# Fused attention and two Strassen-Winograd MLPs on one core: block results, their whole operands and the weight ring laid out anew

**Trace summary.** One profiled execution on the slowest core, in us unless ns is written; L12 is line 12 of the kernel. 1 busy time (PEld: TensorE's weight loads), 2 busy tenths in 40 slices (PEclk: granted clock), 3 DMA queues, 4 the chain that ended last, 5 costly groups with the idle time before them and its releaser, 6 DMA issues. The chain is left out here.

```text
span 1061.0 us, 13998 instructions
## 1 busy us (share of the span) xinstructions
PE 999.6 (94%) x4668; PEld 826.2 (78%) x4668; DVE 737.2 (69%) x956; ACT 536.5 (51%) x936; POOL 620.6 (58%) x568
## 2 busy tenths in 40 slices
PE   7999888989999998999999978999998999999998
PEld 4555444548898887998999867999987899899987
DVE  4877679997757487875258778476569687337765
ACT  5888776953434364543445444344354554444531
POOL 4443446697998365764556554665645566556633
PEclk9999999999999999999999999999999999999999
DMA  5788788865765242333633376433332333543336
GB/s 170 248 289 279 257 279 254 267 217 184 218 194 164 67 123 85 117 108 99 206 108 110 90 256 213 127 106 110 105 100 78 112 105 97 176 145 112 106 120 207
DMA packets 123285, 170.00 MB, mean 160 GB/s; under 512 B 14160, under 2 KB 120144, under 8 KB 123216
## 3 DMA queue, kind: packets, MB, share of 16 engines
q1 hardware_dynamic: 123216, 169.13, 51.7%
HBM read 131.73 MB, written 37.36 MB: 159 GB/s over the span
## 5 line engine op out<-in xcount | busy, mean ns | idle before, releaser
L522 POOL TENSOR_TENSOR w_lo<-whole,w_hi 128x384 fp32r<-128x384 f32 x420 | 471.9, 1140 | 312.5 <-ACT w_hi L660 311.9
L609 PE MATMUL acc<-a_hi,w_hi 128*128 128x448 f32 x882 | 325.5, 369 | 10.7 <-POOL w_lo L522 5.4
L660 ACT ACTIVATE w_hi<-whole 128x384 fp32r<-128x384 f32 x420 | 214.4, 519 | 229.8 <-DMA whole<-s_store 157.7
L609 PE MATMUL acc<-a_hi,w_lo 128*128 128x448 f32 x882 | 322.8, 366 | 0.0
L609 PE MATMUL acc<-a_lo,w_hi 128*128 128x448 f32 x882 | 322.8, 366 | 0.0
L609 PEld LDWEIGHTS acc<-a_hi,w_hi 128*128 128x128 f32 x882 | 166.1, 188 | 32.6 <-issue 10.3
L609 PEld LDWEIGHTS acc<-a_hi,w_lo 128*128 128x128 f32 x882 | 166.1, 188 | 13.4
L609 PEld LDWEIGHTS acc<-a_lo,w_hi 128*128 128x128 f32 x882 | 166.1, 188 | 12.8
L609 PE MATMUL acc<-b_hi,w_hi 128*128 128x448 f32 x378 | 143.9, 381 | 23.7 <-POOL w_lo L522 10.6
L494 POOL TENSOR_TENSOR raw_w<-raw_w 128x384 f32<-128x384 f32 x96 | 101.0, 1054 | 99.6 <-DMA raw_w<-w_in 93.9
L561 PE MATMUL acc<-prob,v_one 128*128 128x448 f32 (+1 forms) x384 | 143.9, 565 | 7.5 <-DMA v_one<-v_in 7.3
(11 more groups left out here) (65 smaller groups left out, 940.4 us busy)
## 6 DMA issues: line engine op xcount, KB each, us to landing
whole<-s_store SPq DMA_DIRECT2D x240, 192.0 KB, 2.4
whole<-w_in SPq DMA_DIRECT2D x180, 192.0 KB, 2.4
raw_w<-w_in SPq DMA_DIRECT2D x24, 768.0 KB, 7.2
s_store<-raw_w SPq DMA_DIRECT2D x24, 768.0 KB, 8.7
qk_raw<-qk_in SPq DMA_DIRECT2D x24, 480.0 KB, 5.8
part_store<-sig SPq DMA_DIRECT2D x24, 224.0 KB, 2.9
sig<-part_store SPq DMA_DIRECT2D x24, 224.0 KB, 3.8
out<-sig SPq DMA_DIRECT2D x24, 224.0 KB, 2.3
```

Source lines behind the costliest of these rows:

```text
L522: nc.gpsimd.tensor_tensor(w_lo[:, n % RING, :], whole[:, n % RING, :], w_hi[:, n % RING, :].bitcast(F32), ALU.subtract).then_inc(w_lo_done, 1)
L609: last = nc.tensor.matmul(bank(q, BANK_OF[i]), w[:, n % RING, cols], m[:, i, c, :], start=(i < 4 and c == 0 and t == 0), stop=(c == KCH - ...
L660: nc.scalar.activation(w_hi[:, n % RING, :], whole[:, n % RING, :], ACT.Copy).then_inc(w_hi_done, 1)
```

**Starting point.**

| | us |
|---|---|
| median of three runs | 1064.49 |
| lowest and highest | 1063.9, 1066.39 |
| the profiled execution, its own time | 1062.95 |
| its span in the trace | 1061.0 |
| TensorE busy (94% of the span) | 999.6 |
| VectorE busy (69%) | 737.2 |
| GpSimd busy (58%) | 620.6 |
| ScalarE busy (51%) | 536.5 |

**Computes.**

```python
def reference(q, k, v, cap, moe_w1, moe_w2, moe_w3, moe_w_out, moe2_w_gate, moe2_w_val, moe2_w_out):
    # q, k, v: (4, 12, 448, 64) f32
    scores = (q @ k.transpose(0, 1, 3, 2)) / sqrt(64)
    scores = cap * tanh(scores / cap)
    attn = exp(scores - scores.max(-1, keepdims=True))
    attn = attn / (attn.sum(-1, keepdims=True) + 1e-09)
    x = (attn @ v).transpose(0, 2, 1, 3).reshape(1792, 768)
    # MLP 1, all weights 768 x 768
    h = maximum(maximum(x @ moe_w1, x @ moe_w2), x @ moe_w3)
    x2 = h @ moe_w_out
    # MLP 2, hidden width 1536
    g = x2 @ moe2_w_gate
    return (g / (1 + exp(-g)) * (x2 @ moe2_w_val)) @ moe2_w_out
```

**Patch.**

`blk` is gone. The f32 blocks and differences now stand where the low part will be written (`a_whole` lies on `a_lo`, `b_whole` on `b_lo`), B12 in the place of T3 and T2 in the place of T4, and the low part is made in place; T4 can thus be formed only after T2's low part. The waits of `block_free` go. All three chunks of x (EARLY = KCH) are differenced, cast and split during attention, a block at a time: casts by ScalarE between its exponentials, in place of VectorE's two wide casts, and low parts by GpSimd. The later x, with its differences made by VectorE during attention, is stored as seven blocks per chunk, each chunk with one DMA. It is loaded and split while the last three quads of the first super run. The freed room gives a ring of 14 weight tiles with casts 10 ahead, and three V buffers in place of two; raw weight buffers go from four to three. Ten weight tiles are cast and split within attention. In each quad VectorE's low parts are spread otherwise, and ScalarE's casts of the last two operands of an event move from the end of its quad to the start of the next, the first of them behind `take_p1`.

```diff
-EARLY = 2
-RING = 10
-AHEAD = 8
-FIRST_HI = 9
-RAWS = 4
+EARLY = KCH
+RING = 14
+AHEAD = 10
+FIRST_HI = AHEAD
+NV = 3
+RAWS = 3
+B12_AT = J_T3
+T2_AT = J_T4
+LO_ORDER = (J_T2, J_B11, J_T1, J_T3, J_B22, J_B21, J_T4)
+X_SPLIT = {}
+for _c in range(KCH):
+    for _n, _late in enumerate((0, 1, 2, 2, 3, 3, 4)):
+        X_SPLIT.setdefault(min(LATER + 4 * _c + 2 + _late, ALL_PAIRS), []).append((_c, _n))
+X_LOADS = {(K_OUT21, 0): (0, 0), (K_OUT21, 2): (0, 1), ...}
+X_CASTS = {(K_OUT21, 5): 1, (K_OUT21, 6): 2}
...
-        x_store = nc.dram_tensor("x_store", (KCH, 4, P, SEQ), F32, kind="Internal").ap()
+        x_store = nc.dram_tensor("x_store", (KCH, PROD, P, SEQ), F32, kind="Internal").ap()
+        x_later = at(top[0], "x_later", [P, PROD, KCH, SEQ])
         a_hi = sb("a_hi", [P, PROD, KCH, SEQ], F32R)
+        a_whole = at(top[0], "a_whole", [P, PROD, KCH, SEQ])
         a_lo = sb("a_lo", [P, PROD, KCH, SEQ], F32R)
 ...
-        blk = sb("blk", [P, 8, SEQ])
 ...
             for g in range(ALL_PAIRS):
-                if 1 <= g and g + 1 < ALL_PAIRS:
-                    load_v(g + 1)
                 if g + 2 < ALL_PAIRS:
+                    load_v(g + 2)
                     load_qk(g + 2)
 ...
-                if 2 <= g < LATER + 2:
-                    store_x(g - 2)
-                if g >= 2:
-                    store_sum(g - 2)
+                if g in (5, 9, 13):
+                    store_x((g - 5) // 4)
+                if g >= 1:
+                    store_sum(g - 1)
 ... gpsimd
                 early_sums(g)
-                if g >= LATER + 4 and g % 4 == 0 and (g - LATER) // 4 <= EARLY:
-                    early_lo((g - LATER) // 4 - 1)
+                if 0 <= g - LO_FROM < FIRST_HI:
+                    weights_lo(g - LO_FROM)
+                for e, n in X_SPLIT.get(g, ()):
+                    x_lo(e, n)
 ... scalar
+                if c >= 2 and g in X_SPLIT and c - 2 < len(X_SPLIT[g]):
+                    operand_hi(*X_SPLIT[g][c - 2])
 ...
+                    if q > 0 and event_of(q - 1) is not None and i < 2:
+                        operand_hi(event_of(q - 1), 5 + i)
-                        elif i == 6:
-                            for n in range(5, PROD):
-                                operand_hi(e, n)
+                    for _ in range(X_CASTS.get((q, i), 0)):
+                        operand_hi(*loaded.pop(0))
 ... vector
-                nc.vector.tensor_copy(a_hi[:, :, e, :], blk[:, 0:PROD, :]).then_inc(x_hi_done, 1)
 ...
+            def difference(e, which):
 ...
+                else:
+                    dve.wait_ge(*block_ready(e, J_B21))
+                    if e < EARLY:
+                        dve.wait_ge(x_lo_done, PROD * e + X_ORDER.index(J_T2) + 1)
+                    else:
+                        dve.wait_ge(op_lo_done, ready(J_T2, e))
+                    nc.vector.tensor_tensor(t4, b21, t2, ALU.subtract).then_inc(done, 1)
```

More of the change, by code:

```diff
@@ L67 @@
 LATER = ALL_PAIRS // 2
[L68 removed]
+SLOT_OF = (J_B11, B12_AT, J_B22, J_B21)
 STEPS = CH * ALL_PAIRS
@@ L76 @@
 V_ONE = V_MIXED + P + HEAD_DIM
-RING_FROM = 6
-HI_FROM = 18
-RAWS = 4
+NV = 3
+RING_FROM = 4
+HI_FROM = 6
+LO_FROM = 7
+RAWS = 3
 EARLY_SUMS = ALL_PAIRS
@@ L125, in event_of, with hi_order, lo_order, differences_of @@
         return KCH * (STAGES * s + (ST_GV0, ST_GV1)[n]) + g
-    if kind == "out" and s + 1 < SUPER:
-        return KCH * STAGES * (s + 1) + g
-    return None
+    return None
+X_LOADS = {(K_OUT21, 0): (0, 0), (K_OUT21, 2): (0, 1), (K_OUT21, 4): (1, 0),
+           (K_OUT21 + 1, 0): (1, 1), (K_OUT21 + 1, 2): (2, 0), (K_OUT21 + 1, 4): (2, 1)}
+X_CASTS = {(K_OUT21, 5): 1, (K_OUT21, 6): 2}
+X_CASTS.update({(K_OUT21 + 1, i): 1 + i % 2 for i in range(PROD)})
+X_CASTS.update({(K_OUT21 + 2, i): 1 + int(i < 1) for i in range(PROD)})
+def hi_order(e):
+    return X_ORDER if e // KCH % STAGES == ST_X else HI_ORDER
+def lo_order(e):
+    return X_ORDER if e // KCH % STAGES == ST_X else LO_ORDER
+def differences_of(e):
+    return e - KCH * (1 + e // (KCH * STAGES))
 def build(nc, w_in, qk_in, v_in, cap_in, out):
@@ L195, in build @@
         qk_loaded = [sem(f"qk_loaded{i}") for i in range(2)]
-        v_loaded = [sem(f"v_loaded{i}") for i in range(2)]
+        v_loaded = [sem(f"v_loaded{i}") for i in range(NV)]
         qk_hi_done = sem("qk_hi_done")
@@ L205, in build @@
         norm_done = sem("norm_done")
-        x_stored = [sem(f"x_stored{i}") for i in range(4)]
+        x_stored = [sem(f"x_stored{c}") for c in range(KCH)]
+        later_t_done = sem("later_t_done")
         x_t_done = sem("x_t_done")
-        x_hi_done = sem("x_hi_done")
         x_lo_done = sem("x_lo_done")
@@ L237, in build @@
         out_stored = [sem(f"out_stored{i}") for i in range(4)]
-        x_loaded = [sem(f"x_loaded{i}") for i in range(4)]
+        x_loaded = [[sem(f"x_loaded{c}_{i}") for i in range(2)] for c in range(KCH)]
         t_done = sem("t_done")
@@ L265, in operands, with whole_at, whole_operand @@
             return (b_hi, b_lo) if stage % STAGES in (ST_H, ST_GV0, ST_GV1) else (a_hi, a_lo)
+        def whole_at(e, place):
+            stage, c = divmod(e, KCH)
+            return (b_whole if stage % STAGES in (ST_H, ST_GV0, ST_GV1) else a_whole)[:, place, c, :]
+        def whole_operand(e, j):
+            return whole_at(e, T2_AT if j == J_T2 and e // KCH != STAGES else j)
         def c11_taken(q):
@@ L281, in c11_taken, with block_ready @@
             return out_done, 4 * part_index(q) + 2
-        def block_ready(e, slot):
+        def block_ready(e, place):
             stage, c = divmod(e, KCH)
             s, kind = divmod(stage, STAGES)
-            if kind == ST_X and s == 0:
-                return norm_done, LATER + 4 * c + SLOT_OF.index(slot) + 1
             if kind == ST_X:
-                return x_loaded[SLOT_OF.index(slot)], 16 * (c + 1)
-            order = (J_B22, J_B11, J_B12, J_B21).index(slot) + 1
+                assert s == 0
+                return norm_done, LATER + 4 * c + SLOT_OF.index(place) + 1
+            order = (J_B22, J_B11, B12_AT, J_B21).index(place) + 1
             if kind == ST_H:
@@ L296, in block_ready, with operand_made @@
                 return {J_B22: (c22_done, q + 1), J_B11: (x2_first, s * KCH + c + 1),
-                        J_B12: (c12_done, q + 1), J_B21: (c21_done, q + 1)}[slot]
+                        B12_AT: (c12_done, q + 1), J_B21: (c21_done, q + 1)}[place]
             f = kind - ST_GV0
             return valued, 4 * ((2 * s + f) * KCH + c) + order
[L301 to L305, removed]
+        def operand_made(e, j):
+            stage, c = divmod(e, KCH)
+            if stage == STAGES:
+                return x_loaded[c][int(j >= 4)], 16
+            if j in (J_T1, J_T2, J_T3, J_T4):
+                order = (J_T1, J_T2, J_T3, J_T4).index(j) + 1
+                return (x_t_done, 4 * e + order) if e < EARLY else (t_done, 4 * differences_of(e) + order)
+            return block_ready(e, j)
         def ready(j, e):
-            return PROD * (e - EARLY) + SPLIT_ORDER.index(j) + 1
+            return PROD * (e - EARLY) + lo_order(e).index(j) + 1
         block = ctx.enter_context(nc.Block())
@@ L353, in store_late, with store_x @@
                                  late_block(i, n)).then_inc(late_stored[i % LATE_RAWS], 16)
[L355 to L358, removed]
+            def store_x(c):
+                sp.wait_ge(later_t_done, 4 * (c + 1))
+                sp.dma_start(x_store[c, :, :, :].rearrange("n p f -> p n f"),
+                             x_later[:, :, c, :]).then_inc(x_stored[c], 16)
             def load_weights(n):
@@ L414, in load_part, with load_x @@
                 sp.dma_start(sig[:, slot, :], part_store[n, slot, :, :]).then_inc(part_loaded[slot], 16)
[L416 to L422, removed]
+            def load_x(c, half):
+                some = slice(0, 4) if half == 0 else slice(4, PROD)
+                sp.dma_start(a_whole[:, some, c, :],
+                             x_store[c, some, :, :].rearrange("n p f -> p n f")).then_inc(x_loaded[c][half], 16)
             sp.dma_start(cap[:, :], cap_in).then_inc(cap_loaded, 16)
@@ L438, in _ @@
                     load_raw(g + 1)
-                if 2 <= g < LATER + 2:
-                    store_x(g - 2)
-                if g >= 2:
-                    store_sum(g - 2)
-            for g in range(ALL_PAIRS, ALL_PAIRS + 2):
-                store_sum(g - 2)
+                if g in (5, 9, 13):
+                    store_x((g - 5) // 4)
+                if g >= 1:
+                    store_sum(g - 1)
+            store_sum(ALL_PAIRS - 1)
             sp.wait_ge(value_done, STEPS)
@@ L449, in _ @@
             load_late(0)
-            for i in range(4):
-                sp.wait_ge(x_stored[i], 16 * KCH)
+            for c in range(KCH):
+                sp.wait_ge(x_stored[c], 16)
             for q in range(ALL_QUADS):
@@ L472, in _ @@
                         load_part(q, 2)
```

(193 more changed lines are left out.)

77 lines of the change are left out of this document (30 added, 47 removed).

**After the run.** The kernel now needs 2.8% less time.

| | before | after |
|---|---|---|
| median, us (four runs each) | 1064.20 | 1033.99 |
| lowest and highest | 1060.7, 1066.39 | 1031.2, 1036.05 |
| the profiled execution: its time, its span | 1062.95, 1061.0 | 1036.05, 1034.3 |
| TensorE busy, idle in the span | 999.6, 61.4 | 992.4, 41.9 |
| mean granted clock | 0.988 | 0.996 |

The ratio is 0.9718, with a 95% interval of 0.9692 to 0.9744: 30 us less by the medians, 26.7 by the spans. The spans split into 19.5 us less TensorE idle time and 7.2 us less busy time for the same 4668 matmuls.

What follows compares the result with a forecast made beforehand. TensorE, busy 999.6 of 1061.0 us, was taken to bound the kernel, with its idle time and slow clock to be won: 9 + 4 + 9 + 5 = 27 us, so about 1037 us, range 1020 to 1053 us.

Steps and rivals of the forecast that it cites:

- Stage starts, 9 us: In the MLPs, 16.0 us of TensorE waits for weights' low parts in 12 stops; casts 10 ahead would win 9 us.
- waits for the late chunk: In the MLPs, some of the won 16.0 us of waits for low parts would turn into these; 9 us counted won.
- Attention, 9 us: Later half of attention: less waiting for q and k (8.1 us) and V (7.3 us), VectorE soon the bound; 9 us won.
- its end, 4 us: End of attention: 1.8 us of issue, a stop for the next low part and the slow-clock stretch go, 4 us.
- The wait for q and k: Later half of attention: TensorE waits 8.1 us for their split, behind VectorE's early operands; part of 9 us won there.
- the twelve differences of the later x: Later half of attention: VectorE gets these added at about 1.4 us each, while two casts of 3.42 us leave it.
- The third V buffer: Later half of attention: should remove most of V's 7.3 us wait, though the DMA engines get 2 MB more.
- Between the supers, 5 us: Between the supers: blocked ScalarE and VectorE cost TensorE time, clock sinks to 0.91; loading x with differences ready saves 5 us.
- The way to the other side: VectorE falls behind, T4 waits for T2's low part at stage starts: about 35 us new stops, 1072 us; slower 0.09.

**Why the prediction was right, and where its reasons were not.**

The forecast of 1037 us, faster, came from four terms: 9 us in attention, 4 at its end, 9 at stage starts, 5 between the supers. The kernel took 1033.99 us, 0.9718 of before. The main cause is where weight casts stand in ScalarE's queue when a stage starts. Before, they stood behind the casts of the operands B21 and T4, which wait for VectorE, and TensorE stopped up to 1.8 us for the weight's low part, 16.0 us in all, with slow matmuls behind several of the stops (55 of the MLPs' matmuls in before lasted over 0.48 us, 16 after). Casting weights nine products ahead in the old kernel, nothing else, gave 1048.9 us against 1065.0. In the new kernel, with weights cast eight ahead again and B21 and T4 cast in their old place, ahead of the weight, the time was 1066.5 us against 1062.1 of the old one beside it. By the spans that is 29.1 us over the new kernel. It is more than the MLPs had won (18.1 us), while attention's gain stayed: without either remedy the new MLPs are 10.9 us slower than the old ones.

Term by term the span of the profiled executions fell by 10.7 us at stage starts where 9 were forecast, by 9.1 between the supers where 5 were, and by 7.1 for attention and its end where 13 were. That the sum comes out at 27 is in part luck: attention missed by 6 us what the others gave over.

**Stage starts, 9 us.** The largest wait was picked rightly and the net is near. The stages of three quads (out1, part, out), the one between the supers left out, take 17.8 us less, and the max and gate/val stages behind the first max give 7.1 us back, which leaves 10.7. The step that failed is the reason, "with casts 10 ahead": with 8 ahead in the new kernel the time is 1032.3 us and no stop for a weight's low part comes back. The moved casts of B21 and T4, which the prediction didn't weigh, do the same work. Each remedy was enough where it stood alone, the distance in the old kernel and the moved casts in the new one; with neither, the stops are there. A distance of 10 with the casts in their old place has no run.

**What is given back.** The prediction expected waits for the late chunk. Most of it came as waits for VectorE's sums: `sig` from 1.1 to 6.7 us, in eleven stops of up to 0.6, and `u` from 6.4 to 11.3. The old kernel with nine ahead has 4.9 us for `sig` too, so the new places aren't needed for it. The new kernel with both cast remedies undone has 7.3 us in spite of its 20.2 us of stops, so TensorE arriving sooner doesn't explain all of it either. What does is open.

**Attention, 9 us, and its end, 4 us.** Together 8.8 us came up to the first MLP matmul, and 1.7 went back in the stage behind it, 7.1 in place of 13. The wait for q and k, which was to shrink, rose from 14.7 to 15.6 us in the whole run. It did shrink in the later half: from 135 to 240 us TensorE waited 8.1 us for it in before, in two waits of up to 5.1, and in the kernel after

```profile
PE acc L595 <- DVE qk_lo L815: 4.5, 4, 1.5
```

In the earlier half it grew. From 6 to 100 us it was 6.6 us in before, all of it at the start, and in the kernel after

```profile
PE acc L595 <- DVE qk_lo L815: 8.6, 3, 6.8
```

From 100 to 135 us it was nothing and is 2.6 us. The prediction placed the twelve differences of the later x in the later half; the kernel makes them in the first twelve pairs, as the later x comes first. It also priced a difference at 1.4 us, by a row of one at 244 us, behind attention; in the kernel after the twelve took 0.6 to 1.4 us, 0.9 in the mean, and the eight of before's attention 0.62. The first twelve pairs took 1.9 us longer, the last twelve 8.8 less.

The third V buffer, taken for most of 7.3 us, is worth about 1 us at most: with two buffers TensorE waits 3.0 us for V and 4.2 less for q and k. Two wide VectorE casts put back as dead load cost 2.4 us of the 6.8 they last, 3.8 by the ratios. Of what is left, 1.8 us is the stop at attention's end, which did go; some 3 us of attention's gain have no experiment behind them. The lumps of four differences and a wide cast in one run, the order of SyncE's queue and the blocks' places remain as candidates.

In place of the stop at the end a new one of 3.1 us came at 276 us, where VectorE makes the next stage's first low parts while GpSimd is still busy with weights. (It is 1.8 us with weights cast 8 ahead, and 1.1 with both cast remedies undone.) The kernel after, VectorE and then TensorE:

```profile
276.56 2.23 DVE L873 TENSOR_TENSOR b_lo<-b_whole,b_hi 128x448 fp32r<-128x448 f32 x2
...
278.71 0.61 DVE L972 TENSOR_TENSOR u<-acc,u 128x448 f32<-128x448 f32 x1
```

```profile
279.38 0.74 PE L659 MATMUL acc<-a_hi,w_hi 128*128 128x448 f32 x1 [3.10 <-DVE u L972]
```

The sum `u` stands behind two low parts in VectorE's queue, and TensorE stands behind `u`. The next stretch shows what it costs on top, a clock of 0.50 for 5 us:

```profile
280.00:285.00 5.00, 5.00 (x15) 4.44 (x14) 3.41 (x5) 0.00 (x0) 5.00 (x5) 0.50 0.13 39
```

**Between the supers, 5 us.** The mechanism is borne out, its size was off: 9.1 us. Idle time fell by 5.9 us and the clock stayed at 1.00 where it was 0.93. With four differences per chunk made on VectorE again the kernel took 1044.5 us, with runs from 1039.2 to 1051.0, and this stage 10.9 us more in the profiled one, which bears out that having them ready counts; how much of it is their place in one lump isn't shown. But this is a stage start as well. The idle time of before holds a stop of 1.8 us for a weight's low part, and with both cast remedies undone the stage takes 5.8 us more. So part of the 9.1 us belongs to the main cause.

**The way to the other side.** New stops at stage starts from T4, made only after T2's low part, were the fear. At the stage start looked at closely, that low part was ready nearly four microseconds ahead of T4's difference, which followed B21 at once as in the old kernel; the dependence cost nothing there. What does lengthen the stops, where the old cast order is kept, is four low parts in 3.06 us in place of 2.22 ahead of B21: 2.79 us in place of 1.78. The fourth of them starts 0.15 us behind a low part of GpSimd's and lasts 1.44 us in place of 0.62.

**What to carry to other kernels.**

When an engine waits for a small, early thing (a weight's low part), look at what stands ahead of it in the queue of the engine that makes it, before giving it more buffers: here one constant was worth 16 us in the old kernel, and in the new one moving two casts behind others kept the stops away without it. Undo remedies one at a time and together: the cast distance alone was worth 16 us in one kernel and nothing in the other, and only the pair undone showed what the two carry. Price a stop with the slow clock behind it, not by its length alone.

**What the runs showed of the hardware.**

VectorE's low parts (128 x 448, two inputs in SBUF) took 0.62 us in the median where GpSimd was idle and 1.42 us where it was busy throughout (0.61 and 1.41 in before, where they aren't made in place). The Trainium skill, "SBUF — State Buffer", section "SBUF: two separate sides", says that such a VectorE operation and GpSimd take one port pair in turns, and that the one that comes later blocks for the whole instruction; the lengthened durations agree. So do two cases at a stage start: in the new kernel with both cast remedies undone a low part of VectorE's that started 0.15 us behind GpSimd's took 1.44 us, and in before one that started 0.04 us ahead took 0.62 and GpSimd's 1.45.

The granted clock fell to its lower level (0.50 of full speed, 1.2 of 2.4 GHz) in a stop of 3.1 us, for the 16 matmuls behind it: 0.57 us and not 0.37 each, with the next one starting 0.37 us and not 0.2 later. That is 2.7 us for a stop of 3.1.

Single VectorE instructions lasted far longer than their kind: 17.25 us in the run with the differences made on VectorE, 6.58 us in the one with casts 8 ahead in the new kernel, both a 128 x 448 operation that otherwise takes 0.6 to 1.4. No run here shows the cause.
